# A unit's second head on partitions 64 to 111, key-value products by head, state operations one slot earlier, first gate product begun on two thirds of x

## What was changed

The second head of a unit moves from partitions 48 to 95 up to partitions 64 to 111; tensors with the heads on partitions get 128 partitions. Blocks that are transposed get 64 columns a head, of which the last 16 are cleared once at the start. The key-value product of both heads (96 x 96 a batch) becomes two of 48 x 48, and the state's sum needs no mask. `next_state` moves from slot 6 to slot 5, ahead of `feed_lo`. The first gate product of chunk 1 is begun on blocks 0 and 1 of x in the first chunk's program, with the transposes of `open_chunk` between it and the product on block 2. To make room, `near32` and a third of the masks move into the end of `g_lo`.

```diff
+    DP = P // 2
+    HP = 2 * DP
+    KP = DP + D
...
-        head_mask = common.put("head_mask", [HD, 2])
+        head_mask = common.put("head_mask", [HP, 2])
...
-        rf = at.put("rf", [P, J, 2, D])
-        kg = at.put("kg", [P, J, 2, D])
-        tb = at.put("tb", [P, 2, D])
+        rf_wide = at.put("rf", [P, J, 2, DP])
+        kg_wide = at.put("kg", [P, J, 2, DP])
+        tb_wide = at.put("tb", [P, 2, DP])
+        rf, kg, tb = rf_wide[:, :, :, 0:D], kg_wide[:, :, :, 0:D], tb_wide[:, :, 0:D]
...
-        kh = at.put("kh", [P, B, HD])
+        kh = at.put("kh", [P, B, KP])
...
-        state = at.put("state", [HD, G, B, HD])
-        near_mask = at.put("near_mask", [P, 3, 16])
-        near32 = at.put("near32", [P, B, 2, 32])
+        state = at.put("state", [HP, G, B, HD])
+        near_mask = at.put("near_mask", [P, 2, 16])
+        near_mask_16 = Region(g_end - 4 * B * 2 * 32 - 64).put("near_mask_16", [P, 16])
+
+        def near_mask_of(i):
+            return near_mask[:, i, :] if i < 2 else near_mask_16[:, :]
+        near32 = Region(g_end - 4 * B * 2 * 32).put("near32", [P, B, 2, 32])
...
-        IDENT_DONE, CONST_DONE = 6, 30
+        IDENT_DONE, CONST_DONE = 7, 31
...
                 for j in range(J):
-                    last = nc.tensor.transpose(psum[0:HD, bank, j * P:(j + 1) * P], src[:, j, :, :], ident[:, :])
+                    last = nc.tensor.transpose(psum[0:HP, bank, j * P:(j + 1) * P], src[:, j, :, :], ident[:, :])
...
             def transpose_keys(n):
                 for b in range(B):
-                    last = nc.tensor.transpose(psum[:, TR, b * HD:(b + 1) * HD], kd[:, b, :], ident[0:HD, 0:HD])
+                    last = nc.tensor.transpose(psum[:, TR, b * KP:(b + 1) * KP], kd[0:KP, b, :], ident[0:KP, 0:KP])
...
             def key_value(n, parity, bank=MISC):
                 for b in range(B):
-                    last = mm(psum[0:HD, bank, b * HD:(b + 1) * HD], kh[:, b, :], vn[:, parity, b, :],
-                              start=True, stop=True)
+                    for h in range(2):
+                        cols = slice(b * HD + h * D, b * HD + (h + 1) * D)
+                        last = mm(psum[h * DP:h * DP + D, bank, cols], kh[:, b, h * DP:h * DP + D],
+                                  vn[:, parity, b, h * D:(h + 1) * D], start=True, stop=True)
...
-            def up(m, f, part):
+            def up(m, f, part, blocks=range(KC)):
...
-                for c in range(KC):
+                for c in blocks:
...
-                last.then_inc((gate_done, val_done)[part], 1)
+                if blocks[-1] == KC - 1:
+                    last.then_inc((gate_done, val_done)[part], 1)
...
                 transpose_x(0, 2)
                 transpose_next(G, MISC)
-
-            def chunk(c, m, last=False):
+                up(0, 0, 0, range(KC - 1))
+                open_chunk(1)
+                up(0, 0, 0, (KC - 1,))
+
+            def chunk(c, m, begun=False, last=False):
                 pe.wait_ge(td_ready, c * G + 1)
                 for g in range(G):
-                    for slot in range(SLOTS):
+                    for slot in range(1 if begun and g == 0 else 0, SLOTS):
...
-            pe.wait_ge(clear_ready, 3)
+            pe.wait_ge(clear_ready, 6)
...
-            chunk(1, 0)
+            chunk(1, 0, begun=True)
...
             def first_state(n):
+                act.wait_ge(clear_ready, 7)
                 for h in range(2):
-                    kv = psum[0:HD, KV_EARLY, 0:B * HD].rearrange("p (b x) -> p b x", b=B)[:, :, cols]
-                    nc.scalar.activation(state[:, n, :, cols], kv, ACT.Copy, scale=head_mask[:, h:h + 1]
-                                         ).then_inc(sup.sem, 1 + h)
+                    rows = slice(h * DP, h * DP + D)
+                    kv = psum[rows, KV_EARLY, 0:B * HD].rearrange("p (b x) -> p b x", b=B)[:, :, cols]
+                    copy(state[rows, n, :, cols], kv).then_inc(sup.sem, 1 + h)
...
             def next_state(n, g, bank=MISC):
                 for h in range(2):
                     cols = slice(h * D, (h + 1) * D)
-                    kv = psum[0:HD, bank, 0:B * HD].rearrange("p (b x) -> p b x", b=B)[:, :, cols]
-                    nc.vector.scalar_tensor_tensor(state[:, g, :, cols], kv, head_mask[:, h:h + 1],
-                                                   decayed[:, :, cols], op0=MUL, op1=ADD).then_inc(sup.sem, 1)
+                    rows = slice(h * DP, h * DP + D)
+                    kv = psum[rows, bank, 0:B * HD].rearrange("p (b x) -> p b x", b=B)[:, :, cols]
+                    tt(state[rows, g, :, cols], kv, decayed[rows, :, cols], ADD).then_inc(sup.sem, 1)
...
                 elif slot == 5:
                     result_in_blocks(dve, tt, n, c, g, 0)
+                    next_state(n - 1, (g - 1) % G, VAL)
                     feed_lo(m, FPU * g + 1)
                 elif slot == 6:
                     result_in_blocks(dve, tt, n, c, g, 1)
-                    next_state(n - 1, (g - 1) % G, VAL)
                     near_weights(n)
...
-            nc.vector.memset(state[:, G - 1, :, :], 0.0).then_inc(clear_ready, 1)
+            nc.vector.memset(rf_wide[:, :, :, D:DP], 0.0).then_inc(clear_ready, 1)
+            nc.vector.memset(kg_wide[:, :, :, D:DP], 0.0).then_inc(clear_ready, 1)
+            nc.vector.memset(tb_wide[:, :, D:DP], 0.0).then_inc(clear_ready, 1)
+            nc.vector.memset(state[:, :, :, :], 0.0).then_inc(clear_ready, 1)
             dve.wait_ge(const_ready, IDENT_DONE)
-            dve.wait_ge(clear_ready, 4)
+            dve.wait_ge(clear_ready, 7)
```

More of the change, by code:

```diff
@@ L89, in build_program @@
         base = (nc.sbuf_base + 63) // 64 * 64
-        size = (nc.sbuf_usable_end - base) // 64 * 64 - 64
+        size = (nc.sbuf_usable_end - base) // 64 * 64
         ctx.enter_context(nc.sbuf_tensor("arena", [P, size // 4], F32))
@@ L111, in build_program @@
         x_lo = common.put("x_lo", [P, KC, TOK], F32R)
-        rd_early = Region(common.at - 4 * TOK).put("rd_early", [HD, B, C])
+        rd_early = Region(common.at - 4 * TOK).put("rd_early", [HP, B, C])
         late = Region(x_at)
@@ L122, in build_program @@
         g_lo = common.put("g_lo", [P, 2, TOK], F32R)
+        g_end = common.at
         other = Region(common.at)
@@ L149, in build_program @@
         kw1 = at.put("kw1", [P, 2, D])
-        rf = at.put("rf", [P, J, 2, D])
-        kg = at.put("kg", [P, J, 2, D])
-        tb = at.put("tb", [P, 2, D])
-        decayed = Region(at.at).put("decayed", [HD, B, HD])
+        rf_wide = at.put("rf", [P, J, 2, DP])
+        kg_wide = at.put("kg", [P, J, 2, DP])
+        tb_wide = at.put("tb", [P, 2, DP])
+        rf, kg, tb = rf_wide[:, :, :, 0:D], kg_wide[:, :, :, 0:D], tb_wide[:, :, 0:D]
+        decayed = Region(at.at).put("decayed", [HP, B, HD])
         pairs = at.put("pairs", [P, 2, NPAIR, D])
@@ L157, in build_program @@
         vtmp = at.put("vtmp", [P, 2, 6, D])
[L158 to L162, removed]
+        totals = {l: at.put(f"total{l}", [HP, B * (C >> l)]) for l in range(2, 8)}
+        rd_usual = at.put("rd", [HP, B, C])
+        kd = at.put("kd", [HP, B, C])
+        ks = {l: at.put(f"ks{l}", [HP, B, C if l < 4 else HALF]) for l in LEVELS}
+        rz = {l: at.put(f"rz{l}", [HP, B, 2, HALF]) for l in LEVELS}
         att = at.put("att", [P, B, 2, C])
-        kh = at.put("kh", [P, B, HD])
+        kh = at.put("kh", [P, B, KP])
         y_nat = at.put("y_nat", [P, B, DM])
         y_blk = at.put("y_blk", [P, J, DM])
-        state = at.put("state", [HD, G, B, HD])
-        near_mask = at.put("near_mask", [P, 3, 16])
-        near32 = at.put("near32", [P, B, 2, 32])
+        state = at.put("state", [HP, G, B, HD])
[4 more added lines that the diff above has]
+        near32 = Region(g_end - 4 * B * 2 * 32).put("near32", [P, B, 2, 32])
         def in_first_chunk(n):
@@ L618, in _ @@
             then(nc.gpsimd.memset(near_mask[:, :, :], 1.0))
+            then(nc.gpsimd.memset(near_mask_16[:, :], 1.0))
             then(nc.gpsimd.affine_select(out=ident[:, :], in_=ident[:, :], compare_op=ALU.not_equal, fill=1.0,
@@ L624, in _ @@
             then(nc.gpsimd.affine_select(out=head_mask[:, 1:2], in_=head_mask[:, 1:2], compare_op=ALU.is_ge,
-                                         fill=0.0, base=-D, pattern=[[0, 1]], channel_multiplier=1))
+                                         fill=0.0, base=-DP, pattern=[[0, 1]], channel_multiplier=1))
             for q in range(4):
                 for i, h in enumerate((4, 8, 16)):
-                    m = near_mask[32 * q:32 * q + 32, i, :].rearrange("p (n i) -> p n i", i=h)
+                    m = near_mask_of(i)[32 * q:32 * q + 32, :].rearrange("p (n i) -> p n i", i=h)
                     for lower in (True, False):
@@ L780, in open_chunk @@
                 n = c * G
-                transpose_block(kg, tr_kg, FAR, [(blk.sem, blk_after(n, "kG0")), (rd_ready, n + 1)])
```

(33 more changed lines are left out.)

## The computation

```python
for t in range(S):                                   # S = 768, D = 48
    cur = einsum('bhd,bhe->bhde', u[None] * kt, vt)
    y[:, :, t] = einsum('bhd,bhde->bhe', rt, state + cur)
    state = wt[:, :, :, None] * state + einsum('bhd,bhe->bhde', kt, vt)
x = y.transpose(0, 2, 1, 3).reshape(B * S, H * D)    # 3072 x 384
x = (1 / (1 + exp(-(x @ w_gate)))) * (x @ w_val) @ w_out    # d_ff 1536
r = maximum(x @ w_in, 0)                             # d_ff 2048
return (r * r) @ w_out2
```

## Where the time went without the edit

| | us |
|---|---|
| median of 3 runs | 1051.55 |
| lowest and highest | 1048.69, 1051.62 |
| the profiled execution: its own time | 1050.08 |
| the profiled execution: its span | 1048.1 |
| TensorE (PE) busy | 1028.3 (98%) |
| DVE busy | 613.4 (59%) |
| ACT busy | 518.2 (49%) |
| GpSimd (POOL) busy | 24.5 (2%) |

### Profiler output for the unedited kernel

One profiled execution on the slowest core, in us unless ns is written; L12 is line 12 of the kernel. 1 busy time (PEld: TensorE's weight loads), 2 busy tenths in 40 slices (PEclk: granted clock), 3 DMA queues, 4 the chain that ended last, 5 costly groups with the idle time before them and its releaser, 6 DMA issues.

```text
span 1048.1 us, 25299 instructions
## 1 busy us (share of the span) xinstructions
PE 1028.3 (98%) x10338; PEld 891.2 (85%) x10338; DVE 613.4 (59%) x1605; ACT 518.2 (49%) x1213; POOL 24.5 (2%) x48
## 2 busy tenths in 40 slices
PE   7989999999999999999999999999999999999998
PEld 7878888888788878888888888899998999989898
DVE  7888886877687777768765445242433424234232
ACT  5867756656656565566665444232322323223232
POOL 2011110000000000000000000000000000000000
PEclk9999999999999999999999999999999999999999
DMA  6353212222121121112100801001001010010000
GB/s 186 104 138 100 69 28 60 54 49 50 55 54 45 40 67 44 40 40 69 40 17 2 296 6 39 23 1 61 1 1 61 1 61 1 0 60 0 30 0 30
DMA packets 65697, 52.92 MB, mean 50 GB/s; under 512 B 29232, under 2 KB 58032, under 8 KB 65584
## 3 DMA queue, kind: packets, MB, share of 16 engines
q1 hardware_dynamic: 65152, 51.04, 16.6%
q10 hardware_dynamic: 432, 0.30, 0.1%
HBM read 41.88 MB, written 9.44 MB: 49 GB/s over the span
## 4 chain that ended last, share of the span: by engine, by line
PE 85%; DVE 8%; ACT 4%; issue 2%; POOL 0%; DVEq 0%; POOLq 0%; ACTq 0%
PE psum L842 24%; PE psum L844 24%; PE psum L843 24%; PE psum L668 3%; PE psum L660 2%; PE psum L741 2%; PE psum L746 1%; ACT rz L1032 1%; PE psum L775 1%; PE psum L705 1%; DVE kd L1401 1%; PE psum L812 1%; DVE rd L1393 1%; PE psum L821 1%; DVE g_lo L1551 1%
## 5 line engine op out<-in xcount | busy, mean ns | idle before, releaser
L1007 ACT CAST g_hi<-g_full 128x512 fp32r<-128x512 f32 x120 | 74.5, 621 | 272.8 <-PE psum L844 194.0
L1551 DVE TENSOR_TENSOR g_lo<-g_full,g_hi 128x512 fp32r<-128x512 f32 x120 | 82.7, 689 | 213.0 <-ACT g_hi L1007 213.0
L842 PE MATMUL psum<-x_hi,w_hi 128*128 128x512 f32 x432 | 172.9, 400 | 2.6 <-DVE state L1456 2.6
L844 PE MATMUL psum<-x_hi,w_lo 128*128 128x512 f32 x432 | 168.5, 390 | 0.0
L843 PE MATMUL psum<-x_lo,w_hi 128*128 128x512 f32 x432 | 168.4, 390 | 0.0
L1032 ACT ACTIVATE rz<-rd,head_mask 96x256 f32<-96x256 f32 x220 | 100.2, 506 | 21.6 <-DVE rd L1393 20.6
L842 PEld LDWEIGHTS psum<-x_hi,w_hi 128*128 128x128 f32 x432 | 81.2, 188 | 21.3 <-DVE state L1456 5.1
L844 PEld LDWEIGHTS psum<-x_hi,w_lo 128*128 128x128 f32 x432 | 81.1, 188 | 17.5
L843 PEld LDWEIGHTS psum<-x_lo,w_hi 128*128 128x128 f32 x432 | 81.3, 188 | 15.3
L842 PE MATMUL psum<-g_hi,w_hi 128*128 128x512 f32 x216 | 84.5, 391 | 0.0
L844 PE MATMUL psum<-g_hi,w_lo 128*128 128x512 f32 x216 | 84.1, 389 | 0.0
(11 more groups left out here) (154 smaller groups left out, 2098.6 us busy)
## 6 DMA issues: line engine op xcount, KB each, us to landing
w_raw<-in_moe_w_out SPq DMA_DIRECT2D x7, 768.0 KB, 6.1
vt<-in_v SPq DMA_DIRECT2D x48, 96.0 KB, 2.5
vn<-in_v SPq DMA_DIRECT2D x48, 96.0 KB, 2.6
x_scratch<-x_out SPq DMA_DIRECT2D x18, 256.0 KB, 2.3
x_in<-x_scratch SPq DMA_DIRECT2D x6, 768.0 KB, 4.9
out_y<-o_sb SPq DMA_DIRECT2D x5, 768.0 KB, 4.0
rt<-in_r SPq DMA_DIRECT2D x39, 96.0 KB
kt<-in_k SPq DMA_DIRECT2D x39, 96.0 KB
```

Source lines behind the costliest of these rows:

```text
L842: mm(o, a_hi, b_hi, start=first, stop=False, skip_group_check=True)
L844: return mm(o, a_lo, b_hi, start=False, stop=last, skip_group_check=True)
L1007: return nc.scalar.copy(hi, src).then_inc(ready, 1)
L1551: return tt(lo, src, hi.bitcast(F32), SUB).then_inc(ready, 1)
```

## Measured

The edit hardly moved the run time (+0.49%).

The changed kernel took 1056.44 us (median of 6 runs, 1054.68 to 1057.01) against 1051.54 us; the ratio is 1.0049 with a 95% interval of 1.0035 to 1.0063. It is slower by half a per cent; 1043.5 us was forecast.

A forecast was written before the change was run, and what follows sets the result against it. TensorE, busy 98% of the span between 72 and 570 us, was taken to set the time. Terms of -6.5 + 1 - 2.6 - 0.7 + 0.4 = -8.4 us gave 1043.5 us, range 1039.5 to 1049.5.

The forecast's parts named there:

- TensorE's own work and its waits for other engines: Between 72 and 570 us TensorE, busy 98%, sets the time; DVE and ACT matter only where they make it wait.
- These split products: Key-value products, sixteen of 48 columns on two partition groups: about 0.31 us for 0.62 a unit, -6.5 us in all.
- The key transposes: Key transpose goes from 96 to 112 columns: four take 0.05 us more than 0.55, +1 us over 20 units.
- The waits for the state: State operations, moved ahead of the g_lo difference, take away TensorE's wait of 2.6 us: -2.6 us.
- The gate product begun early: The gate product begun early covers the 0.8 us wait for the totals: -0.7 us.
- The start: Three more memsets stand before TensorE's first product: +0.4 us.
- The strongest way to the other side: Near weights end 1.5 us later; if 0.7 us short in 20 units, without product overlap, about 1062 us; slower overall: 0.08.

## Looking back

### Why the prediction was wrong

The main cause of the measured outcome is TensorE's jump back at the end of its loop over chunks 2 to 4. The change adds instructions to TensorE's program, which moves the loop among the 16 KB blocks (256 instructions) in which instructions are loaded. At the two jumps TensorE stood idle for 4.13 and 4.31 us instead of 1.71 and 1.87, and its clock stood at 1.2 GHz for 3.4 us at each. The two units behind the jumps took 2.96 and 3.24 us more; the whole span grew by 4.6 us. It is shown by moving the loop alone: with 152 instructions more ahead of it, which only wait for a count reached long ago, the changed kernel took 1047.44 us, with 84 more 1046.66 us, and with 256 more, one whole block, 1059.31 us, against 1056.44 us as it was written.

Two steps of the prediction failed, and they weigh about the same. The measured 1056.44 us is 12.9 us above the forecast of 1043.5 us. With the loop moved the changed kernel is 9.0 us faster and the kernel before 3.0 us, so by an estimate from these runs some 6 us of the miss are the jump's. The rest is about the 6.5 us that making the key-value products by head, two of 48 x 48 for one of 96 x 96, was to save.

Point by point:

- The prediction added up TensorE's own work and its waits for other engines, because TensorE sets the time, and put the supply of TensorE's instructions at nothing. This step failed. The sign was there to be read: TensorE's waits of the kernel before begin with 3.6 us in two pieces, put down to "issue", above the waits that the prediction did use, and a change of the instruction count can move them:

```profile
PE psum L660 <- issue: 3.6, 2, 1.9
```

- These split products were to take half the time, 0.31 us for 0.62, as sixteen such products of the attention on four groups of output partitions are much cheaper, and so give 6.5 us over the units. This step failed too. They took 0.49 us, and started 0.15 us later behind the key transpose (0.54 us after its start, 0.39 before). Per unit transpose and products went from 1.01 to 1.03 us: the term is about zero and not -6.5 us. With the product of a batch left whole in the new layout they took 1.16 us, so that the split is worth 0.13 us a unit, and the layout takes it away again. The weight loads show the same: in the new layout the first one of the key-value products starts 0.34 us after the first one of the transposes where the products are whole, and 0.53 us where they are split. The Trainium skill, TensorEngine Tiling (Array Packing), Key Properties, says that a change of tiling mode drains TensorE. The later start here agrees with it: it is 0.10 us more than with whole products (0.54 against 0.44), though no run separates it from the rest.
- The key transposes were to cost 0.05 us a unit, 1 us in all. The mean of one went from 260 to 273 ns, four times 13 ns is 0.05 us: this held. With the point above, the inner units of chunks 2 to 4 (all but the first of a chunk) became 0.03 to 0.10 us longer, where some 0.26 us less was forecast.
- The waits for the state were to go, -2.6 us. They went; three of the six units that had them became 0.6 to 0.8 us shorter (0.76, 0.80 and 0.58 us), two others have the jumps in them. That is more than the waits themselves, 0.5 us at most. These units also contain other small differences, and no run undid the state's move alone.
- The gate product begun early was to save 0.7 us. The first product of the layer starts at 70.50 instead of 71.84 us, the wait for the totals is gone, and the unit is 0.34 us shorter together with the rest.
- The start was to cost 0.4 us. TensorE's first product starts 0.36 us later (3.38 against 3.02), but the clock did not fall early in this execution (0.50 between 13 and 15 us before, 1.00 after), and the first result was there 0.6 us earlier. The clock differs from one execution to the next of the same kernel: the kernel before took 1048.2 to 1049.6 us in executions with a granted clock of 1.000 and 1049.9 to 1057.5 us in all others.
- The strongest way to the other side was a late end of the near weights, which DVE makes and TensorE's next pieces need. They end 1.1 us ahead of their use, and TensorE never waits for them there. The kernel became slower in another way, which the prediction did not name. Its 1062 us for that way were also added up wrongly: 0.7 us in 20 units, no gain from the products and the other terms give 1063.6 us.

With the loop moved in both kernels the change is worth about 1 us, and not 8: with 152 instructions more the changed kernel took 1047.44 us (1045.79 to 1047.94), and the kernel before with 121 more 1048.51 us (1047.61 to 1049.94). The intervals of their ratios to the kernel before overlap (0.9943 to 0.9980 and 0.9962 to 0.9981). The kernel before lost time at its own jumps too: its two gaps became 2.3 us shorter when the loop was moved, and its median 3.0 us.

The traces show instruction packets ahead of each gap's end: in all seven kernels, at both jumps, the last one starts 2.5 to 4.0 us ahead of the first transpose behind the jump. The Trainium skill, Runtime: NRT & Kernel Launch, Instruction fetch mechanics, says that a taken branch to a place outside the blocks that are held forces a DMA fetch of the target before execution goes on. The traces agree. At the first jump the packet starts at 269.0 (before), 271.2 (changed) and 269.4 us (changed, 152 more); in the kernels with gaps of about 4 us it starts 1.3 to 1.6 us after TensorE's products have ended, and in all others 1.7 to 2.2 us before. This does not explain every difference: the kernel before has the same lead as the changed kernel with 152 more, 2.1 us, and yet a gap of 1.71 against 0.95 us.

Which place in a block is good was not settled either. By the count (instructions up to the loop's end, over 256) the loop ends at 0.62 of a block in both kernels with the long gaps, at 0.22, 0.41, 0.94 and 0.95 in the four with the short ones and at 0.93 in the kernel before, whose gap lies between. The one at 0.94, with the whole product, starts only one instruction later than the kernel before, but its gap was 0.77 and not 1.71 us, and it differs from the one before in more than its place.

### What to carry to other kernels

Where an engine runs a loop with a long body, here some 2700 instructions or more than ten blocks, any change that adds or removes instructions ahead of the loop or in it can move the time by more than its own work does: here by 9 us with the work unchanged. Not every loop pays: the second layer's loop on TensorE, 1384 instructions by the same count, shows no wait at its one jump back in either trace. Read the wait put down to "issue" at the jump back in both traces before judging such a change, and if it moved, time the change again with the loop shifted by some dozens of harmless instructions. Do not price a few split products between whole-width ones at the rate of a long row of split products: here 0.13 us of the 0.31 expected came. That the transition takes the rest fits the later start, but was not tested by itself.

### What the runs showed of the hardware

- TensorE's gap at a jump back over some 2700 instructions was 0.56 to 4.31 us, by the loop's place: 4.13 and 4.31 us as changed, 0.95 and 0.57 us with 152 instructions more ahead of it, 1.14 and 1.48 us with 84 more, and 4.01 and 3.85 us with 256 more.
- At each idle stretch of about 4 us the granted clock stood at 1.2 GHz for 3.4 us (changed kernel) or 6.8 us (256 more). It fell between 2 us before and 0.5 us after TensorE went on, and 512-column products under it are listed with 0.63 us each instead of 0.39, 0.43 us from start to start instead of 0.23. At gaps of up to 1.87 us it did not fall.
- Sixteen products of 48 columns on two groups of output partitions took 0.56 us with their tail, the same number on four groups 0.35 us.
